# Second-layer weight transfers of the first expert issued behind block 0's rows, and no filler transposes ahead of block 0

**Profile.** One profiled execution on the slowest core, in us unless ns is written; L12 is line 12 of the kernel. 1 busy time (PEld: TensorE's weight loads), 2 busy tenths in 40 slices (PEclk: granted clock), 3 DMA queues, 4 the chain that ended last, 5 costly groups with the idle time before them and its releaser, 6 DMA issues.

```text
span 942.8 us, 13045 instructions
## 1 busy us (share of the span) xinstructions
PE 894.7 (95%) x4164; PEld 707.6 (75%) x4165; DVE 370.3 (39%) x655; ACT 342.0 (36%) x515; POOL 353.8 (38%) x260
## 2 busy tenths in 40 slices
PE   8999999999999999999999988999999999999960
PEld 6567767776668888888888877888888888888850
DVE  5666767686612233223323345422111222222234
ACT  3455555565444344434433341222222222222210
POOL 2113333310116732124421343440622656665554
PEclk8999999999999999999999997999999999999995
DMA  4235454522118899981100094851915789797558
GB/s 98 67 91 142 123 138 109 131 60 51 44 26 276 254 348 348 348 252 46 45 1 1 24 290 157 275 182 63 355 60 196 249 308 349 253 318 250 203 161 273
DMA packets 161169, 164.10 MB, mean 174 GB/s; under 512 B 47876, under 2 KB 117092, under 8 KB 161128
## 3 DMA queue, kind: packets, MB, share of 16 engines
q1 hardware_dynamic: 132856, 96.27, 33.7%
q0 software_dynamic: 19424, 52.43, 17.6%
q10 hardware_dynamic: 8848, 14.88, 4.6%
HBM read 108.35 MB, written 51.95 MB: 170 GB/s over the span
## 4 chain that ended last, share of the span: by engine, by line
PE 88%; DVE 3%; POOL 3%; issue 2%; DMA 2%; ACT 1%; POOLq 0%; ACTq 0%; DVEq 0%
PE ps_po L1604 15%; PE ps_scores L1580 15%; PE ps_po L1389 13%; PE ps_scores L1377 7%; PE ps_scores L1449 4%; PE ps_ab L1440 4%; PE ps_ab L1438 4%; PE ps_ab L1439 4%; PE ps_scores L1451 4%; PE ps_scores L1450 4%; PE ps_scores L1361 4%; PE ps_scores L1589 3%; PE ps_ab L1344 2%; PE ps_ab L1335 1%; POOL y_low L785 1%
## 5 line engine op out<-in xcount | busy, mean ns | idle before, releaser
L635 POOL TENSOR_TENSOR w_lo<-w_raw,w_hi 128x2048 fp32r<-128x2048 f32 (+1 forms) x44 | 166.7, 3789 | 158.1 <-DMA w_hi<-in_moe_w_dram 48.4
L1389 PE MATMUL ps_po<-probs,v_sums 128*128 128x258 f32 (+1 forms) x384 | 141.1, 490 | 1.6 <-ACT o_sums L845 1.6
L690 POOL TENSOR_TENSOR h_gate<-h_quad,h_over 128x512 f32<-128x512 f32 x48 | 61.8, 1288 | 158.0 <-ACT h_quad L874 157.6
L1036 DVE TENSOR_REDUCE row_max<-ps_scores 128x1 f32<-128x768 f32 x96 | 91.7, 957 | 68.9 <-PE ps_scores L1361 68.3
L1389 PEld LDWEIGHTS ps_po<-probs,v_sums 128*128 128x128 f32 x384 | 67.3, 191 | 60.2 <-issue 55.0
L833 ACT ACTIVATE probs<-ps_scores 128x768 f32<-128x768 f32 x96 | 77.8, 810 | 81.1 <-PE ps_scores L1377 81.1
L1204 DVE TENSOR_SCALAR h_relu<-ps_scores 128x512 f32<-128x512 f32 x27 | 18.7, 692 | 224.8 <-PE ps_scores L1580 224.7
L669 POOL TENSOR_TENSOR X_T<-o_sums,row_rinv 64x512 f32<-64x512 f32 (+1 forms) x32 | 34.2, 1088 | 147.6 <-DMA row_rinv<-rr_dram 147.5
L1604 PE MATMUL ps_po<-w_hi,h_T_hi 128*128 (+1 forms) x216 | 87.1, 403 | 0.0
L1580 PE MATMUL ps_scores<-w_hi,x_T_hi 128*128 (+1 forms) x216 | 84.9, 393 | 0.0
L1580 PE MATMUL ps_scores<-w_hi,x_T_lo 128*128 (+1 forms) x216 | 84.7, 392 | 0.0
(11 more groups left out here) (214 smaller groups left out, 1531.7 us busy)
## 6 DMA issues: line engine op xcount, KB each, us to landing
w_raw<-in_moe_w_dram SPq DMA_DIRECT2D x32, 1024.0 KB, 7.3
w_hi<-in_moe_w_dram POOLq DMA_DIRECT2D x30, 1024.0 KB, 7.8
rows_dram<-zero_row SPq DMA_DIRECT2D x1, 26624.0 KB, 82.0
done_dram<-zero_row SPq DMA_DIRECT2D x1, 7936.0 KB, 104.6
x_rows<-rows_dram ACTq DMA_DIRECT2D x29, 256.0 KB, 5.6
done_dram<-y_rows ACTq DMA_DIRECT2D x27, 256.0 KB, 3.9
w_hi<-in_moe_w_in_dram POOLq DMA_DIRECT2D x8, 512.0 KB, 4.8
w_raw<-in_moe_w_in_dram SPq DMA_DIRECT2D x8, 512.0 KB, 4.0
```

The source lines that it names most:

```text
L635: return pool.tensor_tensor(w_lo[:, slot, bass.ds(at, n)], w_raw[:, slot, bass.ds(at, n)], w_hi[:, slot, bass.ds(at, n)].bitcast(F32), ALU ...
L1036: dve.reduce_max(mx[:, h % 2, t:t + 1], s_bank(s), AX_X).then_inc(s_max_made, 1)
L1389: ins = pe.matmul(ps_po[:, at:end], VS[:, n % 2, c, :], Pf[:, g % 3, at:end], start=(c == 0), stop=(c == QT - 1))
```

**Old kernel.**

| | before |
|---|---|
| time, median of 3 runs | 943.53 us (942.1 to 943.63) |
| profiled execution, its own time | 944.42 us |
| span of the profiled execution | 942.8 us |
| TensorE matmul busy | 894.7 us (95%) |
| VectorE, ScalarE, GpSimd busy | 370.3, 342.0, 353.8 us |
| mean granted TensorE clock | 0.974 |

**Task.**

```python
x = attention(q, k, v, proj)                  # 1536 tokens x 512
x = gate(x @ moe_w_in) @ moe_w_out            # 512 -> 2048 -> 512
logits = x @ w_gate + log1p(exp(x @ w_noise)) * noise
top2, top2_w = softmax over the two largest logits of each token
for e in range(8):
    for k in range(2):
        mask = top2[:, k] == e
        h = maximum(x[mask] @ w1[e], 0.0)     # 512 -> 1024
        out[mask] += top2_w[mask, k, None] * (h @ w2[e])   # 1024 -> 512
```

**Patch.** SyncE and GpSimd wait for block 0's row load to have landed (`s_x_loaded`) before they issue the raw and the casting transfers of quarters 2 and 3 of the first expert. GpSimd's scatters of the last two token tiles stand behind its casting transfers, in program order, as before. The eight filler transposes ahead of block 0's first layer are taken out.

```diff
@@ SyncE, in the loop over experts
                     sp.wait_ge(s_blocks_done, end)
+                if e == 0:
+                    sp.wait_ge(s_x_loaded, 16)
                 expert_raw(e, 2, at)
                 expert_raw(e, 3, at)
@@ GpSimd
             for t in range(CH + 1, END):
                 scatter(t)
+            pool.wait_ge(s_x_loaded, 16)
             expert_hi(0, 2, first_at)
             expert_hi(0, 3, first_at)
             for t in range(END, NT):
@@ TensorE
             b_xT(0)
             r_logits(END + 3)
-            idle(8)
             b_h(0, 1, 0, (0,))
             ranks(NPH - 1)
```

**Effect.** Run time stayed within half a per cent, up by 0.46%.

| | before | after |
|---|---|---|
| time, median of 10 runs each | 943.43 us (941.74 to 944.02) | 946.8 us (945.41 to 949.72) |
| ratio of after to before | | 1.0046, 95% interval 1.0034 to 1.0058 |
| span of the profiled execution | 942.8 us | 946.3 us |
| TensorE matmul busy | 894.7 us | 892.8 us |
| mean granted TensorE clock | 0.974 | 0.975 |

The change makes the kernel slower, by 3.4 us between the medians. The ratios in this document are estimated from all the executions and are not the quotient of the two medians, which is 1.0036 here; the two ways differ by up to 0.1%, which is about 1 us. One execution of the kernel before among those timed with the experiments took 1145.74 us at a granted clock of 0.745 and is left out of their ratios. TensorE does 1.9 us less of busy work and idles more.

The account below looks back on a forecast made before the run. The second layer's weights were taken as the last wait, with TensorE busy to the end behind it. -0.5 + 3.5 = +3.0, less about half a microsecond, gave +2.5 us: 946.0 us, range 942.0 to 948.5.

Parts of the forecast that it names:

- The rows come early, and block 0's first layer with them: Block 0's rows, loaded without company, take 2.6 us; block 0 starts near 564.7, some 5 us earlier, at full clock.
- None of that gain reaches the end, because the weights are the last wait: Block 0's second layer waits for its weights, so the some 5 us gained at its start do not reach the end.
- The low clock before "was mostly hidden" behind a wait for the weights: Before the change, low clock on 3.5 us worth of work lay ahead of the weights wait and cost little.
- The weights would be ready half a microsecond sooner than before: Raw transfers of 7.0 us each land near 579; VectorE's last subtraction ends near 581.3 instead of 581.8: -0.5 us.
- The half microsecond that the forecast took off because the second transfer would lose its company: The second raw transfer runs without company towards its end, taking about half a microsecond off the +3.0 sum.
- The low clock moves onto block 0's second layer and costs 3.5 us: TensorE idles from about 574 to 581, the clock drops on block 0's second layer, nothing catches up: +3.5 us.
- The strongest way to the other side: Raw transfers take about 5 us each, last quarter ready at 577.3, clock holds: 939.0 us; faster by over 0.2%, chance 0.20.

**Why the prediction was right, and which of its terms were off.**

The kernel loads each 1 MB quarter of the weights twice, raw and cast to its high part, and VectorE subtracts one from the other; quarters 2 and 3 belong to the second layer. The change makes the raw and the casting transfers of the first expert's second-layer weights wait until block 0's rows have landed, and drops eight filler transposes. The forecast was 2.5 us slower, 946.0 us; measured were 946.8 us against 943.43 before, 3.4 us slower. The direction and the total were right. The reason was right in part: the forecast put the whole loss on TensorE's clock and had the weights sooner than before, while by the traces about two thirds of the loss is that they are later. That the total came so near is luck.

**The main cause.** The weights of block 0's second layer are late, above all their two raw transfers. From the issue of the row load to the start of VectorE's subtraction on the last weight quarter it took 17.60 us before and 19.77 after, +2.17 us, and in the end VectorE waited 5.17 us for the raw transfer. (These are single traces; two other kernels with the same transfers had 19.27 and 21.31.) With SyncE's wait alone taken out, so that the raw transfers go early and all else is as in the change, that distance was 14.23 us and the kernel took 940.23 us against 942.98 for before: 0.21% faster (interval 0.07 to 0.34%), where the change is 0.46% slower. With the waits alone and the fillers kept the loss was the same 0.46%.

**The rows come early, and block 0's first layer with them.** Right. The transposes of the rows started 2.85 us behind the issue of the load instead of 8.04, at full clock. The forecast took 2.6 us from other row loads of the trace before (561.92 + 2.6 is 564.5, where it wrote 564.7; nothing hangs on it). The queue that issues a transfer gives it no right of way: the row load is on ScalarE's queue, the weights on SyncE's and GpSimd's, and it took 5.2 us longer beside them. The Trainium skill, "DMA: Bandwidth & Descriptors", section "Issuing engines are not separate DMA queues", says that transfers started by these engines run on the same 16 DMA engines and interleave; this trace agrees, with 8.04 against 2.85 us.

**None of that gain reaches the end, because the weights are the last wait.** Right: TensorE waited 10.50 us for block 0's second ReLU, which VectorE, in order, takes behind the last quarter.

**The low clock before "was mostly hidden" behind a wait for the weights.** This reading was wrong. There was no such wait before: TensorE ran without a pause from 569.96 us to past block 0, its transposes of the second ReLU at 582.61 waited for nothing, and VectorE's last quarter waited for no transfer. So the 3.5 us that the low clock cost there were on the path, as was the wait of 5.47 us for the rows. The change does save both, and the later wait of 10.50 us takes more than both back. An estimate from these rows: before, 5.47 us of waiting, 3.5 of clock and 0.9 of fillers (at full clock, from 90 such transposes in 9.99 us), 9.9 in all; after, waits of 0.28, 0.57 and 10.50 us and 1.5 of clock, 12.9 in all; the difference of 3.0 us stands beside 3.4 measured.

**The weights would be ready half a microsecond sooner than before.** This step failed in size and sign. The raw transfers were put at 7.0 us each, the median of three in the trace before. Taken one by one, those three took 5.0, 7.0 and 13.1 us, and only the last ran beside the casting transfers from its start: the median was that of another load. After the change the two took 5.1 and 11.6 us, 16.8 from the issue of the first to the landing of the second where 14.0 was forecast, beside both casting transfers, eight scatters and block 1's rows, at a DMA share of 1.19 and 1.03 in the two stretches of 5 us from 570. The half microsecond that the forecast took off because the second transfer would lose its company did not come either. These 2.8 us are nearly all of the amount by which the start was misjudged (0.5 sooner forecast, 2.2 later measured, 2.7 in all). The start of the transfers, 565, was forecast right. The order of the two is a part of the delay: with the second raw transfer issued beside the first the last quarter started 1.45 us sooner and the loss was 0.23% (0.14 to 0.32%) instead of 0.46% (0.34 to 0.58%). That the bytes are the rest is likely and not isolated: with the casting transfers early and the raw ones still behind the rows it was still 0.20% slower than before (0.06 to 0.34%).

**The low clock moves onto block 0's second layer and costs 3.5 us.** Right that it moves, too large in size. TensorE idled from 574.6 to 585.1; the granted clock was 0.50 by 578 and still 0.50 at 587 to 588, and 0.93 in the next microsecond. So about 3 us of work ran at half clock, where before it was 7 us (569.96 to about 577), and that longer stretch is what the forecast carried over. From the start of the last quarter to block 1's second-layer transposes it was 15.77 us against 14.52 before: 1.25 us. With TensorE kept busy through the wait the clock stayed at 1.00 and the distance was 14.34, which prices it at 1.4 us; that kernel was still 0.37% slower than before (0.22 to 0.51%), so the clock is the smaller cost. The Trainium skill, "TensorE: Matmul & The Clock Gate", "Part 1: The HAM clock gate", gives two states, 1.2 GHz for an idle array and 2.4 GHz for a busy one. The trace agrees: the single microseconds here read 0.50 and 1.00, but for those in which the clock changed, and the 0.69 and 0.79 of stretches of 5 us hold both.

The terms were -0.5 + 3.5 - 0.5 = +2.5 us forecast, and +2.2 + 1.25 = +3.4 us measured. The weights, with the half microsecond that was taken off for them, were put 3.2 us too low and the clock 2.25 us too high, so most of the two errors cancels.

**The fillers.** The forecast gave them no price. Taken out alone they left the time within what the runs can tell (0.9994, interval 0.9980 to 1.0007, so a gain of up to 1.9 us is not excluded); put back into the change they left the loss at 0.46%, as TensorE then waited 9.94 us in any case.

**The strongest way to the other side**, raw transfers of about 5 us and a clock that holds, did not come: the first raw transfer took 5.1 us, the second 11.6. The kernel with the raw transfers early came nearest to it, 0.21% faster, and there the clock fell as well.

**What to carry to other kernels.**

A transfer held back so that an urgent small one lands sooner has a deadline of its own. Add its size at the load that the queues will have then, and one transfer behind another if they are chained, to the new start, and compare with its first use. Read the price of a transfer from one that ran under the same load, and not from a median over several loads. Here 256 KB of rows were sped up by 5.2 us at the price of 4 MB that were needed within 20 us of it and had no such slack; holding back only the 2 MB of casting transfers, which go in parallel, kept most of the row gain (3.43 us from issue to transposes, against 2.85 with all held back and 8.04 before) and made the kernel 0.21% faster than before. And a wait removed from in front of a stage is worth nothing until the next wait is priced, together with the clock at which the stage behind it will run.

**What the runs showed of the hardware.**

The granted clock does not follow the length of one wait. In the kernel with the raw transfers early, TensorE waited 0.86 and 0.60 us around block 0's transposes, and its clock went to half at about 566.4, in the middle of matmuls that ran back to back; later a wait of 2.76 us had the clock at half before work began again:

```profile
565.00:566.00 1.00, 0.40 (x3) 0.34 (x3) 0.69 (x2) 0.40 (x2) 0.75 (x1) 1.00 0.31 57
566.00:567.00 1.00, 1.00 (x5) 0.82 (x4) 0.86 (x9) 0.00 (x0) 0.95 (x1) 0.73 0.69 219
567.00:568.00 1.00, 1.00 (x3) 0.78 (x3) 0.64 (x5) 0.21 (x1) 0.69 (x2) 0.50 1.20 358
```

In the kernel with the casting transfers early a longer wait, 3.23 us, left it at full:

```profile
581.00:582.00 1.00, 0.00 (x0) 0.00 (x0) 1.00 (x3) 0.00 (x0) 1.00 (x1) 1.00 0.00 0
```

Also not expected: two raw transfers of 1 MB issued side by side took 5.8 and 11.1 us, much as the two chained ones (5.1 and 11.6), so both had landed about 12 us after the first was issued instead of 16.8. The casting ones beside them went from a median of 10.2 to 12.7 us, and block 1's row load from 5.9 to 8.7: at full queues what one transfer gained others paid.
